# Attention into two feed-forward layers: one q load asked for earlier, and the k copy taken ahead of the pooled exponentials

**Trace summary.** One profiled execution on the slowest core, in us unless ns is written; L12 is line 12 of the kernel. 1 busy time (PEld: TensorE's weight loads), 2 busy tenths in 40 slices (PEclk: granted clock), 3 DMA queues, 4 the chain that ended last, 5 costly groups with the idle time before them and its releaser, 6 DMA issues.

```text
span 981.8 us, 18320 instructions
## 1 busy us (share of the span) xinstructions
PE 956.3 (97%) x6902; PEld 901.6 (92%) x6902; DVE 618.1 (63%) x1087; ACT 472.6 (48%) x1112; POOL 200.4 (20%) x216
## 2 busy tenths in 40 slices
PE   6799999999999999999999999999999999999998
PEld 5699999999999999999999999999899999999996
DVE  5778756565655566656546666666866657766642
ACT  4757544444545454545444543444643435544432
POOL 2200211001210011200011133333333333333310
PEclk7689999999999999999999999999999999999999
DMA  8336220111310122101041052222442222422201
GB/s 198 104 115 164 68 68 20 44 44 44 84 29 20 44 60 76 43 20 44 14 136 50 25 161 66 65 65 65 129 131 74 86 65 65 130 66 65 71 27 65
DMA packets 129352, 71.41 MB, mean 73 GB/s; under 512 B 63248, under 2 KB 120304, under 8 KB 129264
## 3 DMA queue, kind: packets, MB, share of 16 engines
q1 hardware_dynamic: 128224, 69.94, 25.2%
q10 hardware_dynamic: 1040, 0.29, 0.1%
HBM read 60.76 MB, written 9.44 MB: 72 GB/s over the span
## 4 chain that ended last, share of the span: by engine, by line
PE 87%; ACT 6%; DVE 4%; issue 2%; DMA 1%; SPq 0%; ACTq 0%; DVEq 0%
PE bank L712 27%; PE bank L648 18%; PE bank L662 18%; PE bank L728 15%; ACT sml L771 2%; PE bank L616 2%; PE bank L599 1%; PE bank L609 1%; PE bank L561 1%; PE bank L567 1%; ACT smp L762 1%; PE bank L541 1%; ACT kT L750 1%; DVE wx L1045 1%; PE bank L585 1%
## 5 line engine op out<-in xcount | busy, mean ns | idle before, releaser
L712 PE MATMUL bank<-wx 128*128 128x384 f32 x1512 | 287.6, 336 | 0.6 <-ACT u L947 0.6
L712 PEld LDWEIGHTS bank<-wx 128*128 128x128 f32 x1512 | 267.0, 188 | 14.9 <-ACT u L947 0.9
L662 PE MATMUL bank<-g_hi,wx 128*128 128x288 f32 x1024 | 232.0, 302 | 0.0
L648 PE MATMUL bank<-wx 128*128 128x288 f32 x1536 | 229.8, 298 | 0.0
L648 PEld LDWEIGHTS bank<-wx 128*128 128x128 f32 x1536 | 211.0, 189 | 3.4 <-issue 0.2
L1196 POOL TENSOR_TENSOR raw<-raw 128x256 f32<-128x256 f32 x144 | 142.8, 1011 | 304.0 <-DVE wx L1116 263.7
L662 PEld LDWEIGHTS bank<-g_hi,wx 128*128 128x128 f32 x1024 | 171.4, 188 | 3.5 <-issue 0.2
L728 PE MATMUL bank<-wx 128*128 128x512 f32 x648 | 173.4, 394 | 0.8 <-DVE wx L1116 0.8
L662 PE MATMUL bank<-g_lo,wx 128*128 128x288 f32 x512 | 151.6, 296 | 0.0
L728 PEld LDWEIGHTS bank<-wx 128*128 128x128 f32 x648 | 119.3, 188 | 17.2 <-DVE wx L1116 1.5
L859 ACT ACTIVATE relu<-bank 128x288 f32<-128x288 f32 x128 | 52.4, 409 | 155.7 <-PE bank L648 155.5
(11 more groups left out here) (70 smaller groups left out, 889.4 us busy)
## 6 DMA issues: line engine op xcount, KB each, us to landing
raw<-in_moe_w_b SPq DMA_DIRECT2D x72, 128.0 KB, 2.3
raw<-in_moe_w_a SPq DMA_DIRECT2D x72, 128.0 KB, 2.3
raw<-in_moe_w_out SPq DMA_DIRECT2D x36, 256.0 KB, 2.8
vnat<-in_v SPq DMA_DIRECT2D x32, 144.0 KB
o_transposed<-o_sb SPq DMA_DIRECT2D x8, 576.0 KB, 3.2
o_raw<-o_transposed SPq DMA_DIRECT2D x6, 768.0 KB, 5.6
out<-y SPq DMA_DIRECT2D x18, 256.0 KB, 2.3
natq<-in_q SPq DMA_DIRECT2D x63, 72.0 KB, 2.1
```

Source lines behind the costliest of these rows:

```text
L648: mm = nc.tensor.matmul(HB[:, 0:HALF], wi(w, kd, f), xs(x, c % 2)[:, kd], start=(kd == 0 and j == 0), stop=(kd == KD - 1 and j == 2))
L662: mm = nc.tensor.matmul(ACC[o][:, 0:HALF], wo(w, f, o), g[:, slot % GB, :], start=(f == 0 and j == 0), stop=(f == F1 - 1 and j == 2))
L712: mm = nc.tensor.matmul(dst, left(w, n, a, kd), right(x, i)[:, kd * HC:(kd + 1) * HC], start=(opens and kd == 0 and m == 0), stop=(kd == K ...
```

**Starting point.**

- median of 3 runs: 980.62 us
- profiled execution, its own time: 983.54 us
- its span: 981.8 us
- TensorE busy: 956.3 us (97%)
- VectorE busy: 618.1 us (63%)
- ScalarE busy: 472.6 us (48%)
- GpSimd busy: 200.4 us (20%)
- mean granted TensorE clock: 0.982 of full speed
- chain that ended last: PE 87%, ACT 6%, DVE 4%, issue 2%, DMA 1%

**Reference program.**

```python
def _attn_ref(q, k, v):                      # (4, 8, 576, 64)
    B, H, S, D = q.shape
    factor = 4
    Sd = S // factor
    scale = 1.0 / np.sqrt(D)
    ...                                      # sm_attn: softmax(scale * q k^T) v
    q_d = q.reshape(B, H, Sd, factor, D).mean(axis=3)
    k_d = k.reshape(B, H, Sd, factor, D).mean(axis=3)
    v_d = v.reshape(B, H, Sd, factor, D).mean(axis=3)
    out_up = np.repeat(sm_attn(q_d, k_d, v_d), factor, axis=2)
    pos = np.arange(S)
    mask = np.abs(pos[:, None] - pos[None, :]) < factor
    scores = np.where(mask, scale * np.matmul(q, k.transpose(0, 1, 3, 2)), -1000000000.0)
    ...                                      # softmax of the masked scores, times v
    return out_up + out_local

def reference(...):
    x = attn_out.transpose(0, 2, 1, 3).reshape(B * S, H * D)    # 2304 x 512
    h = np.maximum(x @ w_in, 0.0)                               # d_ff 2048
    x = (s * (h * h) + b) @ w_out
    return ((x @ w_a) * (x @ w_b)) @ w_out2                     # d_ff 1536
```

**Patch.** The request for the sixth unit's q (`load_q(5)`) moves ahead of the request for the fifth weight block. The fifth unit's window of v (`load_vwin(4)`) moves ahead of the request for the fourth block. On ScalarE, the copy of k of every leading unit but those of the first four moves to the head of its tick, ahead of the exponentials. No operation is added or removed.

```diff
             load_block1(2)
             load_q(4)
+            load_vwin(4)
             load_block1(3)
-            load_vwin(4)
+            load_q(5)
             load_block1(4)
-            load_q(5)
...
             def attention(g):
+                for u in at_tick(g, 1, -5, TURN_SKEW):
+                    if leads(u) and not alone(u):
+                        take_k(u)
                 for u in at_tick(g, 6, 2):
                     exp_local(u)
...
                 for u in at_tick(g, 1, -5, TURN_SKEW):
-                    if leads(u):
+                    if alone(u):
                         take_k(u)
                 for u in at_tick(g, 1, -4, TURN_SKEW):
                     take_q(u)
```

**After the run.** The edit hardly moved the run time (-0.41%).

The changed kernel took 976.45 us (median of 6 runs, 976.11 to 976.82), beside 980.52 us for the kernel before in the same comparison (6 runs, 979.50 to 980.95). The ratio is 0.9959 with a 95% interval of 0.9949 to 0.9969: faster by 0.41%, or 4.07 us by the medians. The forecast was 977.7 us, 2.9 us faster.

What follows compares the result with a forecast made beforehand. TensorE, busy 97% of the span, was taken to bound the kernel where the change acts. From 980.6 us, 0.4 us for the sixth unit's q and 2.5 us for the k copy were subtracted: 977.7 us, between 974.8 and 980.0.

Steps and rivals of the forecast that it cites:

- The bound: Where the change acts, TensorE bounds the kernel, busy 97% of the span; only its own idle time counts.
- The q of the sixth unit: Near 47 us, TensorE's 2.9 us wait goes, but the up-projection behind still needs the first ReLU: 0.4 us gained.
- The k copy: Ahead of the q transposes in 12 places, the copy ends some 0.7 us sooner, covering every wait: 2.5 us gained.
- The first of the twelve places: Near 97 us, the copy's earlier end was to cover TensorE's wait ahead of the q transposes, 0.56 us.
- The pooled exponentials: On ScalarE at leading units, they come 0.64 us later yet precede their VectorE reader by over 1 us: no cost.
- The strongest way to a slower kernel: Pooled exponentials bind, their 0.64 us reaching TensorE at 12 places, the copy's wait slack: 987.9 us; slower by over 0.2%, 0.07.
- TensorE's clock: Behind the idle stretch near 47 us, the fall to 0.50 was expected to stay; a held clock would give some 3 us.
- the second theory of the gain: Posed after the measurement: the copy gives the listed 2.5 us, the loads the rest, through a clock that no longer falls.

**Why the prediction was right in direction and nearly a third short in size.**

The main cause of the measured 4.1 us is the k copy. With that copy taken ahead of the pooled exponentials and the loads as before, the kernel took 976.34 us against 980.75, the whole gain; with the two loads moved alone it took 980.27, a ratio of 0.9994 (0.9985 to 1.0003). Of the two terms of the forecast, 0.4 us for the load and 2.5 us for the copy, the second was too small.

- **The bound.** It was said that only TensorE's idle time counts. That held between 60 and 420 us: with the k copy put behind the ReLU of its slot, at 12 places, the kernel took 11.4 us more (992.10 us).

- **The q of the sixth unit.** It was said that its 2.9 us wait is worth only 0.4 us, because the matmuls behind the q transpose need the first ReLU, which VectorE's and ScalarE's work sets. This was right in kind: the 2.9 us wait became 1.5 us of waiting for the ReLU. Timed from the start of that ReLU, the matmuls began 0.81 us later before the change (47.78 less 46.97 us) and 0.45 us later after it (47.47 less 47.02): 0.36 us less, near the forecast. By the clock time of the runs it is not told apart from zero (0.5 us by the medians with the two loads moved alone, within the interval).

- **The k copy, the step that failed.** It was put at 2.5 us, the sum of TensorE's listed waits for it (12 places, mostly 0.18 us). The size was wrong. While the q transposes wait, their weight loads stand too, and those stood 0.38 us at a usual place. From one leading unit to the next, near 130 us, TensorE took 16.97 us with the copy behind the exponentials and 16.58 us with it ahead: 0.39 us each. With the copy moved behind the ReLU the weight loads stood 1.33 us, the matmuls' listed wait was 1.13 us, and the distance was 17.92 us, 1.34 above the shortest. In both cases the cost is the gap of the weight loads. Where nothing is waited for, the q transposes start 0.16 us ahead of the end that the trace gives to the matmuls before them (144.75 us, against 143.08 and a duration of 1.83), so a wait counted from that end leaves this overlap out. The Trainium skill, page "Perfetto Trace Analysis", section "Tensor Engine Instruction (MATMUL, LD_WEIGHTS)", says that the end time of a matmul is estimated and not observed, which fits a wait booked from such an end coming out too short by 0.2 us in both cases.

- **The first of the twelve places gave nothing.** The prediction counted its 0.56 us. The q transposes there did come 0.7 us sooner after the k transposes (97.73 less 94.89 us before, 94.25 less 92.13 after), but a new wait of 0.68 us for VectorE's sum of the attention outputs ended at 103.64 us; ahead of that sum VectorE splits two weight blocks in 1.95 and 1.75 us, work that the change leaves as it was. The distance to the next leading unit was 17.34 us in the changed kernel and 17.34 us with the loads alone. The sum as measured is therefore 11 places of about 0.37 us, 4.1 us in all, beside 12 places and 2.5 us in the prediction. In the traces, the stretch over ten of these places shrank by 3.72 us (109.44 to 407.48 us with the loads alone, 109.47 to 403.79 in the changed kernel).

- **The pooled exponentials.** It was said that their being 0.64 us later costs nothing, as their reader on VectorE comes over 1 us behind. After the change no wait for them has grown (between 60 and 430 us TensorE waits 0.2 us, once, for what follows from them, where it waited 0.4 us in two places before), and the run with the copy alone has the full gain. The strongest way to a slower kernel, 987.9 us, did not come about.

- **TensorE's clock.** It was expected that the fall to 0.50 behind the idle time near 47 us would stay, since some 2 us of idle time stay. In the profiled execution after, it did not: 1.5 us were left and the clock stayed at 1.00. That is not shown to be the work of the change: with the k copy alone, whose q request stood where it had been, TensorE waited only 0.9 us for q in its profiled execution, and the clock stayed at 1.00 there as well. The fall cost about 2.5 us where it came: from the up-projection near 47 us to the first leading unit the kernel before took 47.11 us (47.78 to 94.89), the changed one 44.66 (47.47 to 92.13). It hardly shows in the medians. Of 15 timed executions of the kernel before, 13 took 979.79 to 981.14 us and two took 983.16 and 983.20, close to the 983.54 of the profiled one. That the clock fell in those two as well is likely, but no trace of them was kept.

**What to carry to other kernels.**

When a matmul waits for another engine, price the wait by the gap in the row of weight loads, or by the distance between two like places, and not by the wait booked to the matmuls; with the short waits here the difference is a factor of two (0.38 us against 0.18). A wait for data counts only as far as it outlasts the next thing its followers wait for, so look one step behind it before pricing a load. And check whether the profiled execution sits at its kernel's median before taking a difference of two spans as the change.

**What was not expected of the hardware.**

The moment at which the full clock comes back early in the kernel differs between executions of the same work. In the profiled execution of the kernel before, six matmuls that begin at 42 us took 1.06 us; in that of the changed kernel the same six took 1.81 us, and 1.81 us as well with the k copy alone, which up to there is the kernel before, operation for operation. The timeline and the busy time by stretch, first before, then after the change:

```profile
42.02 1.06 PE L673 MATMUL bank<-wx 128*128 128x288 f32 x6
42.00:44.00 2.00, 2.00 (x17) 1.99 (x16) 1.97 (x3) 1.34 (x2) 0.00 (x0) 1.00 0.08 17
```

```profile
42.05 1.81 PE L673 MATMUL bank<-wx 128*128 128x288 f32 x6
42.00:44.00 2.00, 2.00 (x10) 1.95 (x9) 1.97 (x3) 1.40 (x2) 0.00 (x0) 0.50 0.04 11
```

The half clock costs nothing there, since TensorE waits for q and the first ReLU behind these matmuls: the up-projection that needs both began at 47.78 us in the first of these executions and at 47.27 with the k copy alone. The early full clock even went with the slower execution. TensorE was done by 44.7 us and then waited 2.87 us for q, and the clock fell behind that wait; with the k copy alone it waited 0.91 us and the clock stayed. The Trainium skill, page "TensorE: Matmul & The Clock Gate", section "What's actually happening", says that the point of the transition to the full clock varies, by 500 ns either way. These traces agree that it varies, but by more: the granted clock was 1.00 from 42 us on in the kernel before, and averaged 0.59 from 44 to 46 us with the k copy alone.

The recorded clock itself can be wrong. In the profile with the loads alone it is 1.00 over the whole span, yet the same six matmuls took 1.81 us, as at 0.50:

```profile
42.00 1.81 PE L673 MATMUL bank<-wx 128*128 128x288 f32 x6
42.00:44.00 2.00, 2.00 (x9) 2.00 (x9) 1.97 (x3) 1.32 (x2) 0.00 (x0) 1.00 0.01 2
```

So the mean granted clock of an execution is no measure to compare executions by; the durations of like matmuls are. From 48 to 56 us, where the second theory of the gain needed the full clock, the durations bear the record out: the twelve matmuls of the up-projection that begins near 47.4 us took 1.87 us with the loads alone, and 1.85 us in the changed kernel.

Idle time ahead of heavy work is another matter: with the q request put off by a further weight block, about 3 us, TensorE stood 6.16 us for q, the clock fell to 0.50, and the twelve matmuls of the next up-projection took 3.23 us, against 1.85 in the changed kernel. The kernel took 5.1 us more.
